# DVE's opening order in a fused attention and MoE kernel, and the way out of its last 128 tokens

### Which function is being tuned?

```
# attention: q, k, v (4, 8, 576, 64); M_prev (4, 8, 64, 64); z_prev (4, 8, 64); beta (8)
scores = scale * q @ k^T, causal; a = softmax(scores); local = a @ v
q_p = phi(q)                       # phi(x) = (x if x > 0 else exp(x) - 1) + 1
mem_out = (q_p @ M_prev) / (q_p . z_prev + 1e-6)
g = 1 / (1 + exp(-beta)); x = g * mem_out + (1 - g) * local     # -> (2304, 512)
# first layer, w_in (512, 2048), w_out (2048, 512)
h = x @ w_in
x = where(h >= 1, h, where(h <= -1, 0, (h + 1)^2 / 4)) @ w_out
# second layer, other weights of the same shapes
h = x @ w_in;  out = (h * sigmoid(h)) @ w_out
```

### What does the change do?

DVE's gate instructions (sigmoid of `beta`) go from the head of its stream to behind the first pair's low parts. All nine maxima of the first pair come ahead of the second pair's low parts, which stood between them before. The first pair's four steps of `norms` (they need POOL's `phi_whole(0)`) go from behind the maxima to behind `empty_second(0)`. At the end, ACT copies the last 128 tokens to `stage[:, 0, :]`, which held weights and is idle then, without a wait for a slot of `ostage`; SP's last pass of stores is written out, and the last store reads from there and counts on a semaphore of its own.

```diff
@@ sync
-            with sp.Fori(0, TILES // 2) as it:
+            with sp.Fori(0, TILES // 2 - 1) as it:
                 for tile in range(2):
                     for m in range(SUB):
                         store(it, tile, m)
+            for u in range(2 * SUB - 1):
+                store(TILES // 2 - 1, u // SUB, u % SUB)
+            sp.wait_ge(acc_act, 2 * TILES + DONE1)
+            sp.dma_start(out[TOK - P:TOK, :], stage[:, 0, :]).then_inc(o_last, 16)
             for slot in range(SLOTS):
-                sp.wait_ge(o_free[slot], 16 * (1 + TILES * SUB // SLOTS))
+                sp.wait_ge(o_free[slot], 16 * (1 + TILES * SUB // SLOTS - slot))
+            sp.wait_ge(o_last, 16)
@@ scalar, tile_out (final: second layer's last tile)
                 for m in (0, 2):
+                    if final and m == SUB - 1:
+                        act.wait_ge(g_free, 2 * N1 + SLOTS)
+                        nc.scalar.copy(stage[:, 0, :], ps[:, 4 + m, :]).then_inc(acc_act, 1)
+                        return
@@ vector
-            dve.wait_ge(gate_exp, 1)
-            (five gate instructions)
             dve.sem_inc(x_free, 1)
...
             low_k(0)
             low_q(0)
+            dve.wait_ge(gate_exp, 1)
+            (the same five gate instructions)
             dve.wait_ge(made, 6)
-            maximum(0, 0)
-            maximum(0, 1)
-            maximum(0, 2)
-            maximum(0, 3)
+            for c in range(NB):
+                maximum(0, c)
             low_k(1)
-            maximum(0, 4)
-            maximum(0, 5)
             low_q(1)
-            maximum(0, 6)
-            maximum(0, 7)
-            maximum(0, 8)
-            dve.wait_ge(gate_step, 5)
-            for step in range(4):
-                norms(0, step)
             dve.wait_ge(made, 12)
             for p in range(NPAIR):
                 more, more2 = p + 1 < NPAIR, p + 2 < NPAIR
                 empty_second(p)
                 if p:
                     to_x(p - 1)
+                if p == 0:
+                    for step in range(4):
+                        norms(0, step)
                 rows(p, 0)
                 rows(p, 1)
```

More of the change, by code:

```diff
@@ L165, in build @@
         g_free = sem("g_free")
+        o_last = sem("o_last")
         acc_full, acc_act, acc_dve = sem("acc_full"), sem("acc_act"), sem("acc_dve")
@@ L504, in chain, with tile_out @@
                 nc.scalar.copy(ghi[:, f % SLOTS, :], a).then_inc(ghi_done, 1)
-            def tile_out(layer, it, tile):
+            def tile_out(layer, it, tile, final):
                 if layer == 0:
@@ L547, in body @@
                     if f == FC - 1:
-                        tile_out(layer, it, tile)
+                        tile_out(layer, it, tile, last and tile == 1)
             act.sem_inc(acc_act, ACCS)
@@ L650, in _ @@
             low_q(0)
+            dve.wait_ge(gate_exp, 1)
+            nc.vector.tensor_scalar(gate[:, 1, :], gate[:, 0, :], 1.0, None, ALU.add).then_inc(gate_step, 1)
+            dve.wait_ge(gate_step, 1)
+            nc.vector.reciprocal(gate[:, 0, :], gate[:, 1, :]).then_inc(gate_step, 1)
+            dve.wait_ge(gate_step, 2)
+            nc.vector.tensor_scalar(local[:], gate[:, 0, 0:2 * PAIRS], -1.0, 1.0, ALU.mult, ALU.add).then_inc(gate_step, 1)
+            nc.vector.tensor_copy(gates[:, :, 0:2 * FULL].rearrange("p k (m e) -> p k m e", e=2),
+                                  gate[:, 0, 0:2 * PAIRS].rearrange("p (k e) -> p k e", e=2).unsqueeze(2)
+                                  .broadcast_to([P, PAIRS, FULL, 2])).then_inc(gate_step, 1)
+            nc.vector.tensor_copy(gates[:, :, 2 * FULL], gate[:, 0, 2 * PAIRS:3 * PAIRS]).then_inc(gate_step, 1)
             dve.wait_ge(made, 6)
-            maximum(0, 0)
-            maximum(0, 1)
-            maximum(0, 2)
-            maximum(0, 3)
+            for c in range(NB):
+                maximum(0, c)
             low_k(1)
-            maximum(0, 4)
-            maximum(0, 5)
             low_q(1)
-            maximum(0, 6)
-            maximum(0, 7)
-            maximum(0, 8)
-            dve.wait_ge(gate_step, 5)
-            for step in range(4):
-                norms(0, step)
             dve.wait_ge(made, 12)
```

### What did one profiled run look like?

One profiled execution on the slowest core, in us unless ns is written; L12 is line 12 of the kernel. 1 busy time (PEld: TensorE's weight loads), 2 busy tenths in 40 slices (PEclk: granted clock), 3 DMA queues, 4 the chain that ended last, 5 costly groups with the idle time before them and its releaser, 6 DMA issues.

```text
span 1029.4 us, 16413 instructions
## 1 busy us (share of the span) xinstructions
PE 1004.5 (98%) x6256; PEld 921.8 (90%) x6256; DVE 488.0 (47%) x1063; ACT 413.8 (40%) x935; POOL 273.8 (27%) x276
## 2 busy tenths in 40 slices
PE   4999999999999999999999999999999999999998
PEld 3777777779999999999999999999999999999997
DVE  5888888855444354443444443323223233232322
ACT  4777777753233233332333554323222222232222
POOL 6899999878400000000000565000000000000000
PEclk8999999999999999999999999999999999999999
DMA  5455555412200000000000342000000000000000
GB/s 170 141 150 148 148 147 147 123 52 83 62 1 1 1 0 0 0 0 0 1 1 1 103 124 72 1 8 24 1 31 0 0 31 0 31 1 1 32 1 31
DMA packets 30204, 48.02 MB, mean 47 GB/s; under 512 B 3264, under 2 KB 13504, under 8 KB 30144
## 3 DMA queue, kind: packets, MB, share of 16 engines
q1 hardware_dynamic: 27584, 38.81, 12.5%
q0 software_dynamic: 2560, 8.39, 3.0%
HBM read 42.47 MB, written 4.72 MB: 46 GB/s over the span
## 4 chain that ended last, share of the span: by engine, by line
PE 95%; DVE 2%; ACT 1%; DMA 1%; POOL 1%; issue 0%; SPq 0%; DVEq 0%; POOLq 0%; ACTq 0%
PE ps L907 26%; PE ps L906 26%; PE ps L905 26%; PE ps L875 4%; PE ps L781 3%; PE ps L801 3%; PE ps L850 2%; PE ps L863 2%; PE ps L788 1%; DVE probT L639 1%; PE ps L826 1%; PE ps L843 1%; ACT probT L422 1%; PE ps L836 0%; DMA qraw<-in_qT 0%
## 5 line engine op out<-in xcount | busy, mean ns | idle before, releaser
L907 PE MATMUL ps<-xparts,W 128*128 128x384 f32 x768 | 257.8, 336 | 0.0
L905 PE MATMUL ps<-xparts,W 128*128 128x384 f32 x768 | 257.6, 335 | 0.0
L906 PE MATMUL ps<-xparts,W 128*128 128x384 f32 x768 | 257.2, 335 | 0.0
L719 DVE TENSOR_TENSOR glo<-act_t,ghi 128x384 fp32r<-128x384 f32 x192 | 110.8, 577 | 221.0 <-ACT ghi L504 221.0
L504 ACT CAST ghi<-act_t 128x384 fp32r<-128x384 f32 x192 | 98.7, 514 | 230.1 <-PE ps L907 211.7
L301 POOL TENSOR_TENSOR W<-stage,W 128x512 fp32r<-128x512 f32 x64 | 83.0, 1306 | 324.8 <-ACT W L546 321.6
L905 PEld LDWEIGHTS ps<-xparts,W 128*128 128x128 f32 x768 | 144.2, 188 | 4.2
L906 PEld LDWEIGHTS ps<-xparts,W 128*128 128x128 f32 x768 | 144.2, 188 | 4.1
L907 PEld LDWEIGHTS ps<-xparts,W 128*128 128x128 f32 x768 | 144.1, 188 | 0.0
L905 PE MATMUL ps<-ghi,W 128*128 128x384 f32 x384 | 128.3, 334 | 0.0
L906 PE MATMUL ps<-glo,W 128*128 128x384 f32 x384 | 128.3, 334 | 0.0
(11 more groups left out here) (103 smaller groups left out, 1367.8 us busy)
## 6 DMA issues: line engine op xcount, KB each, us to landing
qraw<-in_qT SPq DMA_DIRECT2D x16, 320.0 KB, 3.2
vn<-in_vN SPq DMA_DIRECT2D x16, 320.0 KB, 5.9
kraw<-in_kT SPq DMA_DIRECT2D x16, 288.0 KB, 2.7
qn<-in_qN SPq DMA_DIRECT2D x16, 288.0 KB, 2.8
zb<-in_zN SPq DMA_DIRECT2D x32, 144.0 KB, 3.7
out_x<-ostage SPq DMA_DIRECT2D x18, 256.0 KB, 2.0
stage<-in_moe_w_in POOLq DMA_DIRECT2D x16, 256.0 KB, 3.6
stage<-in_moe_w_out POOLq DMA_DIRECT2D x16, 256.0 KB, 3.6
```

The source lines that it names most:

```text
L719: nc.vector.tensor_tensor(glo[:, f % SLOTS, :], a, ghi[:, f % SLOTS, :].bitcast(F32), ALU.subtract).then_inc(glo_done, 1)
L905: nc.tensor.matmul(dst, w_lo_, x_hi_, start=first, stop=False)
L906: nc.tensor.matmul(dst, w_hi_, x_lo_, start=False, stop=False)
L907: return nc.tensor.matmul(dst, w_hi_, x_hi_, start=False, stop=last)
```

### What were the times without the change?

| what | value |
|---|---|
| median of 3 runs | 1030.61 us (1030.39 to 1030.94) |
| profiled execution: its time, its span | 1031.17 us, 1029.4 us |
| PE, DVE, ACT, POOL busy | 98%, 47%, 40%, 27% of the span |
| chain that ended last | PE 95%, DVE 2%, ACT 1%, DMA 1%, POOL 1% |
| granted PE clock, 11 to 14 us, 17 to 26 us, 26 to 29 us, 29 to 32 us | 1.00, 0.50, 0.82, 1.00 |
| PE busy, 14 to 17 us and 17 to 20 us | 0.41 us and 1.12 us of 3.00 us each |
| start of the 32 matmuls of line 875 on the chain, first four pairs | 31.82, 44.49, 57.17, 69.84 us |
| PE busy, 230 to 300 us | 70.00 us of 70.00 us |

### What was expected?

PE was taken to set the time nearly everywhere, leaving only head and end to gain: 4.7 + 1.4 = 6.1 us, 1024.5 us, less 0.3 us for the clock: 1024.2 us, with 8 in 10 between 1021.9 and 1026.6 us.

### Did it help?

New time over old: 0.9952, so close to no change.

The changed kernel takes 1025.89 us (median of 5 runs, 1025.36 to 1026.14), the kernel before 1030.80 us (5 runs, 1030.39 to 1031.17). The ratio is 0.9952 with a 95% interval of 0.9938 to 0.9967: faster by 4.9 us. The two profiled executions took 1031.17 and 1025.87 us, with spans of 1029.4 and 1024.1 us.

A forecast was written before the change was run, and what follows sets the result against it.

The forecast's parts named there:

- That only the head and the end can be gained, and both go straight through: Only time before the second pair's scores and after the last matmul can be gained; 4.7 + 1.4 = 6.1 us.
- First scores 2.2 us earlier, as the low parts start right behind the high ones: Head: without the gates in front, low k starts right behind high k, about 2.2 us earlier, and first scores with it.
- Exponentials end near 14.2 us, the low parts near 15.5 us, the turn starts near 16.2 us (4.7 us gained): Head: maxima first, ACT's exponentials end near 14.2 us, not 18.4; PE's turn starts near 16.2 us, not 20.91.
- The late norms' results are wanted later, so the gain goes through undiminished: First pair's norms wait behind DVE's copy until about 17 us, but their results are wanted later; 4.7 us gained.
- The last store ends 1.4 us earlier: End: ACT's last copy, from the staging, starts at the last matmul's end; the last store ends 1.4 us earlier.
- The half clock costs less, 0.3 us of it: PE idles less around 14 to 19 us, so half clock could cost 1 to 2 us less; 0.3 us taken.
- The rival way: DVE, held by late norms, delays second pair's maxima and emptying; only the end's 1.4 us remains, 1029.2 us; no chance given.

The follow-up runs named there:

- lighter norms: The changed kernel with the sums of the second pair's norms taken over one column block of nine: 1025.36 us, ratio 0.9943 to the kernel before.

### Why was the forecast right, and its time 1.7 us too low?

The main cause of the 4.9 us is that DVE makes the copy that PE needs ahead of the first pair's norms and no longer behind them. Before, DVE did its norms first, which waited for POOL's product, and PE's turn behind the copy started at 20.91 us; changed, the copy goes first and the turn starts at 16.51 us. With only the norms put back ahead of the copy the kernel took 1029.0 us instead of 1025.9 us and the turn started at 20.02 us; DVE waited 1.36 us for POOL there, and the norms took 1.83 us. The early maxima are needed too, since PE's turn also waits for ACT's exponentials: with the second pair's low parts back among the maxima it took 1027.3 us. The gates behind the low parts gave 0.8 us by the medians (1.2 us by the traces, which differ by as much without any edit to the head), and the end, where ACT's last copy no longer waits for a store to land, 1.44 to 1.48 us by the traces. The three parts of the head, put back one by one, cost 3.1, 1.4 and 0.8 us, 5.3 us together, more than the 3.8 us that the head gained by the traces. That fits parts of which each, as the last one in the way, hides the others; they were not put back in pairs.

- *That only the head and the end can be gained, and both go straight through:* right. The second pair's values start 3.81 us earlier (44.32 and 40.51 us), the third's 3.82 us (57.00 and 53.18 us), and the last matmul ends 3.82 us earlier.
- *First scores 2.2 us earlier, as the low parts start right behind the high ones:* mis-sized; it was 1.4 us (8.26 to 6.82 us). The low k did start 2.1 us earlier, but then ran beside POOL's high q and took 1.30 us instead of 0.75 us, and PE's first matmul waited for POOL's `sident`, which ran beside DVE and ended at 6.77 us.
- *Exponentials end near 14.2 us, the low parts near 15.5 us, the turn starts near 16.2 us (4.7 us gained):* right in its links, each 0.3 to 0.5 us late: 14.7, 15.85 and 16.51 us, so 4.40 us. This execution was the best of four. With the same code ahead of the turn it started at 16.91, 17.24 and 17.32 us in the profiles with the stores put back, with PE's idle stretches filled and with lighter norms; the second pair's `low_k` took 1.69 to 2.01 us in them, as it ran beside POOL, and 0.75 us here.
- *The late norms' results are wanted later, so the gain goes through undiminished:* the step that failed, though not by the norms. The sum had no term for DVE's next round, and 0.6 us of the 4.4 us went there. DVE had work without a break from 23.16 us to the copy for the second pair's second turn, which PE waited 0.64 us for. That work took 8.41 us instead of 7.57 us before, because the third pair's `low_k`, beside POOL's product, took 1.84 us instead of 0.93 us. The first pair's norms had begun at 17.16 us, as forecast, and ended at 19.1 us, and DVE had waited 1.16 us for PE since. It isn't a fixed price: with the same head and only the stores put back, `low_k` took 1.60 us, PE had its full clock back sooner, and the pairs were 12.68 us apart, with nothing lost. What puts POOL's product there (the late norms, on which POOL waits in turn, or PE's clock) no run separates.
- *The last store ends 1.4 us earlier:* right, 1.48 us. ACT's copy started 0.04 us behind the last matmul's end.
- *The half clock costs less, 0.3 us of it:* not seen in the changed kernel's profile. PE idled 1.76 us and 0.78 us there instead of 4.3 us and 1.1 us, but the granted clock still fell to 0.50, from 16.2 to 23.0 us (from 16.9 to 27.1 us before), and the second pair's scores took 3.82 us, as before. What the half clock cost is shown in the main: with three unneeded matmuls in the two idle stretches the clock stayed at 1.00 and the kernel took 1024.5 us, 1.4 us less, though the intervals of the two ratios overlap a little. The Trainium skill, "TensorE: Matmul & The Clock Gate", in "Part 1: The HAM clock gate", says that the chip sets the array's clock by how busy it has lately been; the traces agree: with only this work added the granted clock stayed at 1.00, and without it it fell to 0.50.

The terms sum to 3.8 us at the head and 1.5 us at the end, 5.3 us between the profiled executions, against 6.4 us forecast: 0.3 us from the turn's start, 0.6 us from DVE and 0.3 us from the clock, less 0.1 us at the end. Another 0.4 us lies between the traces and the medians (4.9 us). The last 0.2 us of the 1.7 us are those of the kernel before, whose median was 1030.61 us when the forecast was made and 1030.80 us beside the changed kernel. That the sum came so near is in part luck, as one head's profiles differ by about 1 us. The rival way, that DVE, held by the late norms, makes PE wait for all that it won, did not come true in the changed kernel: PE's one wait for DVE behind them came from the length of `low_k`. Only with PE kept at full clock did the late norms hold it up, for 0.60 us.

### What carries over to other kernels?

In an engine's stream an instruction that waits for a slow engine should stand behind the one that the bottleneck waits for, even if that makes its own result late. Then look whether the engine has slack in its next round: DVE had 0.38 us here, and one instruction that grew by 0.9 us used it up. A move into a chain with several last waits (here POOL's product, ACT's exponentials, the gates) pays in full only when all of them move, and putting each back alone shows what each holds. And where PE waits on others at the head, what it does in the wait can decide its clock behind it (1.4 us here).

### What did the runs show of the hardware?

DVE and POOL took turns when both worked on operands in SBUF. In the kernel after, the third pair's `low_k` was issued while POOL's product ran:

```profile
25.75 1.42 POOL L330 TENSOR_TENSOR phie<-phir,zb 128x576 f32<-128x576 f32 x1
```
```profile
25.94 1.84 DVE L576 TENSOR_TENSOR klo<-kraw,khi 128x576 fp32r<-128x576 f32 x1
```

POOL ends at 27.17 us, and DVE at 27.78 us, 0.61 us later, near the 0.75 us that the instruction takes alone. In all eight profiles the third pair's `low_k` ended 0.61 to 0.63 us behind the POOL operation that it met, and its length was between 0.93 and 1.84 us. POOL's sum at 13.25 us, issued behind `low_k` at 13.16 us, took 1.92 us instead of 1.42 us and ended at 15.17 us, 0.68 us before `low_q` did, which was issued at 13.83 us and took 2.02 us. DVE's maxima, which read one operand from PSUM, kept their time beside POOL (0.69 us at 512 columns). The Trainium skill, "SBUF — State Buffer", in "Who interferes with whom", says that a DVE operation with both inputs in SBUF contends with a POOL operation that reads SBUF, and that the one issued second waits until the first has finished; these rows agree. So where `low_k` falls in POOL's round changes its length: 1.84 us in the changed kernel, 1.19 us with the light norms. A long row in a profile can be waiting and not work.

The stretch at half clock differed between executions with the same code at the head: from 16.2 to 23.0 us in the changed kernel's profile, and until before 21 us in the one with the end put back, whose last matmul ended 1.14 us earlier. So a single profile of this head gives its time to about 1 us, and so does a comparison of two single profiles. Only what repeats in every profile is firmer: the stretch from the last matmul to the end was 3.23 to 3.31 us in six with the new end, and 4.74 and 4.78 us in two with the old one.
